# Attention and experts on one core: the q/k load moves to ScalarE's queue, in one transfer

**Trace summary.** How to read it: one execution, slowest core, us unless ns; L and a number is a source line. 1 busy time by engine, 2 the same in 40 slices (tenths; PEclk the granted TensorE clock), 3 DMA queues, 4 the chain that set the end, 5 groups by cost and what they waited for, 6 DMA issues and landing times.

```text
span 983.6 us, 14202 instructions
## 1 busy us (share of the span) xinstructions
PE 947.5 (96%) x5455; PEld 853.2 (87%) x5455; DVE 411.8 (42%) x974; ACT 291.6 (30%) x753; POOL 153.3 (16%) x152
## 2 busy tenths in 40 slices
PE   4878999999999999999999999999999999999998
PEld 3767988979898899889989988998899889988997
DVE  4867878886622253222222433222224343122221
ACT  4667655554311143112111422220123222111210
POOL 4667855554200000000000000000000000000000
PEclk9899999999999999999999999999999999999999
DMA  7677654442100021000000211000002120000000
GB/s 208 151 184 184 170 135 110 130 120 68 38 22 1 1 86 57 30 1 1 1 1 1 85 38 50 1 1 1 1 1 64 39 70 11 32 33 16 17 33 33
DMA packets 39570, 54.65 MB, mean 56 GB/s; under 512 B 7600, under 2 KB 30928, under 8 KB 39376
## 3 DMA queue, kind: packets, MB, share of 16 engines
q1 hardware_dynamic: 39504, 53.75, 19.8%
HBM read 47.88 MB, written 5.85 MB: 55 GB/s over the span
## 4 chain that ended last, share of the span: by engine, by line
PE 90%; DMA 5%; DVE 2%; SPq 1%; issue 1%; POOL 0%; ACT 0%; DVEq 0%; POOLq 0%; ACTq 0%
PE bank L763 41%; PE bank L754 41%; PE bank L724 4%; PE bank L738 2%; DMA inv_dram<-probs 2%; PE bank L702 2%; DMA qk_raw<-qk 1%; SPq L270 1%; DMA inv_bc<-inv_dram 1%; DMA bias_dram<-bias_all 1%; DVE probs L575 0%; PE bank L746 0%; DVE sums_eps L587 0%; DVE share_sum L528 0%; DVE pt_lo L624 0%
## 5 line engine op out<-in xcount | busy, mean ns | idle before, releaser
L462 ACT ACTIVATE h_hi<-bank 128x384 fp32r<-128x384 f32 x192 | 94.3, 491 | 575.1 <-PE bank L754 575.1
L754 PE MATMUL bank<-xg_hi,w_hi 128*128 128x384 f32 x768 | 257.0, 335 | 0.0
L754 PE MATMUL bank<-xg_lo,w_hi 128*128 128x384 f32 x768 | 256.8, 334 | 0.0
L754 PE MATMUL bank<-xg_hi,w_lo 128*128 128x384 f32 x768 | 256.7, 334 | 0.0
L763 PE MATMUL bank<-w_hi,h_hi 128*128 128x512 f32 x576 | 228.0, 396 | 0.0
L763 PE MATMUL bank<-w_hi,h_lo 128*128 128x512 f32 x576 | 227.6, 395 | 0.0
L763 PE MATMUL bank<-w_lo,h_hi 128*128 128x512 f32 x576 | 227.5, 395 | 0.0
L630 DVE SCALAR_TENSOR_TENSOR h_lo<-bank,h_hi 128x384 fp32r<-128x384 f32 x192 | 106.9, 557 | 247.9 <-ACT h_hi L462 247.9
L754 PEld LDWEIGHTS bank<-xg_hi,w_lo 128*128 128x128 f32 x768 | 144.2, 188 | 1.0
L754 PEld LDWEIGHTS bank<-xg_hi,w_hi 128*128 128x128 f32 x768 | 144.2, 188 | 1.0
L754 PEld LDWEIGHTS bank<-xg_lo,w_hi 128*128 128x128 f32 x768 | 144.1, 188 | 0.0
(11 more groups left out here) (58 smaller groups left out, 835.0 us busy)
## 6 DMA issues: line engine op xcount, KB each, us to landing
qk_raw<-qk SPq DMA_DIRECT2D x64, 288.0 KB, 4.4
stage<-w SPq DMA_DIRECT2D x128, 128.0 KB, 2.5
inv_bc<-inv_dram SPq DMA_DIRECT2D x32, 144.0 KB, 3.0
out<-acc SPq DMA_DIRECT2D x18, 256.0 KB, 2.0
v_raw<-va SPq DMA_DIRECT2D x32, 128.0 KB, 2.6
bias<-bias_dram SPq DMA_DIRECT2D x21, 128.0 KB, 3.0
bias_dram<-bias_all SPq DMA_DIRECT2D x1, 1024.0 KB, 5.3
v_raw<-vb SPq DMA_DIRECT2D x32, 16.0 KB, 2.4
```

Source lines behind the costliest of these rows:

```text
L462: act.activation(h_hi[:, f * GROUP:(f + 1) * GROUP], ps[:, 0:GROUP], ACT.Relu).then_inc(h_hi_done[f], 1)
L754: last = pe.matmul(ps[:, 0:GROUP], wt[:, w], xt[:, at], start=n == 0, stop=n == 3 * KT - 1)
```

**Timings so far.**

| What | Value |
|---|---|
| time, median of 3 runs | 987.88 us (986.08 to 990.7) |
| the profiled execution: time, span | 985.38 us, 983.6 us |
| TensorE busy | 947.5 us (96%) |
| VectorE, ScalarE, GpSimd busy | 411.8, 291.6, 153.3 us |
| TensorE busy within 0 to 40, 40 to 80, 80 to 120 us | 23.81, 30.38, 36.98 us |
| TensorE busy within 160 to 200 us | 40.00 us |
| q/k load: issues, KB each, median to landing | 64, 288.0 KB, 4.4 us |
| ScalarE's copy of one weight chunk (L438), mean | 408 ns |

**Task.**

```python
scores = scale * np.matmul(q, k.transpose(0, 1, 3, 2))
scores = np.where(mask, scores + bias[None], -1000000000.0)     # mask: 0 <= rel < 128
scores = scores - np.max(scores, axis=-1, keepdims=True)
attn = np.exp(scores)
attn = attn / (np.sum(attn, axis=-1, keepdims=True) + 1e-09)
x = np.matmul(attn, v)                                          # then (2304, 512)
...
p = domain_probs / (domain_probs.sum(-1, keepdims=True) + 1e-09)
for e in range(E):
    h = np.maximum(x @ w1[e], 0.0)
    out += p[:, e:e + 1] * (h @ w2[e])
```

**Modification.**

`load_qk` takes the engine as an argument. The first four heads are still loaded by the sync engine. From head 4 on, ScalarE issues the load of head j+4 in step j, behind the exponents of head j and ahead of its weight copies and of the experts' copies of that step. The load still waits for the remainders of the head that had the buffer. One transfer now fills all 128 partitions, reading the source twice, and the semaphore rises by 16 for a head in place of 32.

```diff
+        def load_qk(eng, n):
+
+            need(eng, q_lo_done, n - 1)
+            need(eng, k_lo_done, n - 1)
+            eng.dma_start(qk_raw[n % 2][:, :], qk[n:n + 1, :, :].to_broadcast([2, DH, 2 * SEQ])).then_inc(qk_in[n % 2], 16)
+
         @block.sync
         def _(sp):
-            def load_qk(n):
-                need(sp, q_lo_done, n - 1)
-                need(sp, k_lo_done, n - 1)
-                for half in range(2):
-                    sp.dma_start(qk_raw[n % 2][half * DH:(half + 1) * DH, :], qk[n:n + 1, :, :]
-                                 .rearrange("a d s -> (a d) s")).then_inc(qk_in[n % 2], 16)
-
...
-            load_qk(0)
-            load_qk(1)
+            load_qk(sp, 0)
+            load_qk(sp, 1)
...
-            load_qk(2)
-            load_qk(3)
+            load_qk(sp, 2)
+            load_qk(sp, 3)
...
-                if live(j + 4):
-                    load_qk(j + 4)
...
             def make_q_hi(n):
-                act.wait_ge(qk_in[n % 2], (n // 2 + 1) * 32)
+                act.wait_ge(qk_in[n % 2], (n // 2 + 1) * 16)
...
                 if j < 2:
                     make_q_hi(j + 2)
+                if live(j + 4):
+                    load_qk(act, j + 4)
                 for c in FIRST_CHUNKS.get(j, ()):
                     weights_hi(c)
...
             def make_k_hi(n):
-                dve.wait_ge(qk_in[n % 2], (n // 2 + 1) * 32)
+                dve.wait_ge(qk_in[n % 2], (n // 2 + 1) * 16)
```

**After the run.** Run time went up by 19.0%.

The changed kernel takes 1175.99 us (four runs, 1174.41 to 1176.4) against 986.98 us for the kernel before on the same chip: 1.1904 times as long, with an interval of 1.1869 to 1.194. I had expected 981.5 us. The profiled execution has a span of 1173.8 us, 190.2 us more than the 983.6 us of before.

A forecast was written before the change was run, and what follows sets the result against it. TensorE bounds the end from about 83 us; earlier, a sync-engine chain of waits per head. Saving 1.0 us on some five heads plus 1 to 2 at the start gives 6 to 7 less: 981.5 us, between 976 and 988.

The forecast's parts named there:

- The sum: Before 83 us: 1.0 us saved on each of some five heads, perhaps 1 to 2 at the start; 6 to 7 less.
- one issue of about 0.6: ScalarE's issue of the load, added to 3.8 us and the weight and first copies: about 5.5 us in all.
- The new limit through ScalarE: Early heads: the load waits for GpSimd's k remainder, holding ScalarE; a loop of about 5.5 us against 6.5.
- The gain at the start: Before 83 us: 1.0 us saved on each of some five heads; the start may give 1 to 2 more.
- the period before: Early chain through the sync engine: reciprocal stores start at 49.51 and 56.07, 6.56 us apart, including two q/k issues of 1.13.
- No cost to TensorE later: Behind 83 us: ScalarE's wait of about 0.9 us and issue of 0.6 fit its idle time; TensorE should not feel them.
- ScalarE's 2.09 us of idle time: Behind 83 us: ScalarE idle before the copies at 173.60, room for about 0.9 us of wait and 0.6 of issue.
- the way to the other side: Four-weight-chunk steps: ScalarE's wait starves TensorE 2 to 3 us in each of four; ends near 993 us; slower has chance 0.06.

**Why the prediction was wrong.**

**The main cause.** I expected 981.5 us and a gain; the kernel went from 986.98 to 1175.99 us, 189 us more. The new transfer repeats its source with the two copies as the outermost dimension, and that leaves two of the 16 DMA engines to carry it. The share of busy DMA engines is 0.13 when these loads hold the queue, a load takes about 12 us on each of the two, and with the other buffer's load ahead of it, it lands 22 us after its issue in place of 4.4. The pipeline of the heads then runs at 13.2 us per head, and these loads make 83.1% of the chain of waits up to 440 us. That the form of the transfer is the cause, and not ScalarE's place, is shown from both sides: the new transfer alone, issued by the sync engine as before, took 1226.23 us; the new place alone, with two half transfers, took 994.13 us. That the number of copies is what counts, and not that rows are read repeatedly, is shown by the same bytes in one transfer with four copies of 32 rows (1043.12 us) and sixteen copies of 8 rows (989.22 us). These two leave out the other rows of a head, so they serve for the time alone.

**The step that failed.** The sum took "one issue of about 0.6" us for the load and left the duration of the transfer itself as it was, so that a head would take about 5.5 us; it measured 22.5 us from issue to landing, and 13.2 us per head. I counted one transfer against two, with the same bytes, and looked only at the engine that issues it. The source pattern in the diff was the place to look: before, each transfer had 64 rows outermost; after, 2 copies. The Trainium skill, page "DMA: Bandwidth & Descriptors", section "Rules for kernel authors", states the rule: an outermost dimension of size c below 16 confines the transfer to at most c engines. The runs agree with it: at two copies the measured share is two engines.

**The new limit through ScalarE: right in kind, and hidden.** I forecast a loop through ScalarE, which waits for GpSimd's remainders, of about 5.5 us per head. With sixteen copies outermost the starts of GpSimd's k remainders of heads 4 and 12 are 27.40 and 73.28, or 5.74 us per head; with two half transfers and so two issues it is 6.24 us. In the kernel as changed, the wait for the data covers this loop.

**The gain at the start: too large.** I took 6.56 us per head as the period before, from one pair of stores, and 1.0 us as the saving on each of five heads, with 1 to 2 us at the beginning. Over heads 4 to 12 the kernel before needs 6.13 us per head (27.23 to 76.23). So the saving with sixteen copies is 0.39 us on each of eight heads: head 12 is 3.0 us ahead (73.28 against 76.23), not 6 to 7. At the beginning nothing is saved (head 4 at 27.40 against 27.23).

**No cost to TensorE later: nearly right behind 83 us, wrong just before.** I held that ScalarE's 2.09 us of idle time would take up its wait, from a row of a step without weight copies, and I priced the way to the other side at 2 to 3 us of TensorE's time in each of the four steps with four weight chunks. The mechanism that I named there, ScalarE's wait holding the copies of the weights and of the experts' input, is what took the lead, but at another place and size. With sixteen copies outermost TensorE was 4.7 us ahead of the kernel before (70.84 against 75.51, the same transposes); one head later, where the experts' products begin, it was 1.0 us ahead (82.22 against 83.23), having waited 6.26 us in place of 3.02 for data that hang on ScalarE's first copy of the experts' input. In the four steps GpSimd's own step grew from 8.16 to 8.98 us, but TensorE lost 0.9 us in all, and its lead was then 0.1 us (119.41 against 119.49). So even with a transfer on all engines the kernel takes 989.22 us, the same as before (ratio 1.001, 0.9989 to 1.0032). The starts are those of one execution of each kernel. Whether a place behind the weight copies would keep the lead was not tried.

**The range.** With 976 to 988 us I allowed for errors of a few microseconds in the pipeline, and for none in the transfer's duration, which was the one thing that the diff changed without a row of the trace to price it.

**What to carry to other kernels.**

When a diff changes the pattern of a transfer, look at the outermost dimension on both sides before anything else: with the same bytes, two copies outermost made the kernel's time 1.19 times as long, and sixteen left it as it was. A low busy share of the DMA engines beside a chain full of transfers was the sign of it here (0.24 beside 83.1%). And take a period from several heads, and idle time from the steps that have the most to do: a single gap in a quiet step says nothing of the busy ones.

**What the runs showed of the hardware.**

- A transfer on a few engines delays transfers of another queue too: with two copies on ScalarE's queue, the sync engine's loads of the reciprocals landed in 6.4 us (median), and with two half transfers on that queue in 3.0, as before. On the same queue it is worse: a store of 2.5 KB landed in 13.9 us behind such a load, against 4.29 to 4.75 us before.
- It can also hold the engine that issues behind it: at the start, the issues of four weight chunks behind two such loads took the sync engine 13.70 us, where they took 2.01 us behind half transfers.
- Over fewer engines the same load needs less engine time in all: 24 us on two, 30 us on four (4 x 7.5), 37 us on sixteen. So four engines were not twice as fast as two, but 7.5 against 12 us. Why a load costs more engine time when it is spread wider was not tested.
